# Asking for a group of first-layer results one tile later in passes two and three of a two-layer mixture-of-experts kernel

**Profile.** One profiled execution on the slowest core, in us unless ns is written; L12 is line 12 of the kernel. 1 busy time (PEld: TensorE's weight loads), 2 busy tenths in 40 slices (PEclk: granted clock), 3 DMA queues, 4 the chain that ended last, 5 costly groups with the idle time before them and its releaser, 6 DMA issues.

```text
span 1126.3 us, 30026 instructions
## 1 busy us (share of the span) xinstructions
PE 1057.9 (94%) x7694; PEld 986.5 (88%) x7695; DVE 792.0 (70%) x1433; ACT 562.2 (50%) x1199; POOL 477.9 (42%) x515
## 2 busy tenths in 40 slices
PE   3999799999999999999999999999689889999996
PEld 2779699898999999999999989999579778999996
DVE  8995999999678755455666776555578975665663
ACT  2334255455454345435665544444675545555652
POOL 1000245556445344444454444445344545444551
PEclk9996699999999999999999999999899898999999
DMA  8437433333323323354564333424885634543420
GB/s 258 128 92 231 105 95 115 113 97 111 107 83 93 89 79 115 95 159 149 171 187 127 100 90 92 115 83 123 288 226 163 177 100 128 151 130 105 112 79 17
DMA packets 103578, 143.02 MB, mean 127 GB/s; under 512 B 27245, under 2 KB 81853, under 8 KB 103276
## 3 DMA queue, kind: packets, MB, share of 16 engines
q1 hardware_dynamic: 84700, 99.74, 30.3%
q0 software_dynamic: 18832, 42.74, 13.0%
HBM read 110.74 MB, written 34.40 MB: 129 GB/s over the span
## 4 chain that ended last, share of the span: by engine, by line
PE 75%; DVE 9%; issue 6%; DMA 4%; ACT 2%; DVEq 1%; POOL 1%; ACTq 0%; SPq 0%; POOLq 0%
PE ps_y L2066 19%; PE ps_y L2072 10%; PE ps_h L2003 7%; PE ps_h L2007 6%; PE ps_h L2004 6%; PE ps_h L2010 6%; PE ps_h L1991 4%; PE ps_h L1823 3%; PE ps_y L2093 2%; PE ps_x L1980 2%; PE ps_x L1981 2%; DVE h_lo L1164 1%; DMA out_dram<-y,write_now 1%; DMA row<-in_moe_w_dram 1%; PE ps_y L2099 1%
## 5 line engine op out<-in xcount | busy, mean ns | idle before, releaser
L2066 PE MATMUL ps_y<-w_hl,h_hi 128*128 128x400 f32 (+1 forms) x1296 | 359.5, 361 | 1.1 <-ACT h_hi L1633 0.9
L1164 DVE SCALAR_TENSOR_TENSOR h_lo<-ps_h,h_hi 128x512 fp32r<-128x512 f32 x392 | 250.7, 684 | 149.7 <-ACT h_hi L1633 142.0
L1633 ACT ACTIVATE h_hi<-ps_h 128x512 fp32r<-128x512 f32 x358 | 196.1, 595 | 213.6 <-PE ps_h L1991 139.9
L2072 PE MATMUL ps_y<-w_hl,h_lo 128*128 128x200 f32 (+1 forms) x1296 | 284.6, 260 | 2.4 <-DVE h_lo L1164 2.4
L2066 PEld LDWEIGHTS ps_y<-w_hl,h_hi 128*128 128x128 f32 x1296 | 236.9, 189 | 1.9 <-ACT h_hi L1633 1.4
L2072 PEld LDWEIGHTS ps_y<-w_hl,h_lo 128*128 128x128 f32 x1296 | 228.3, 192 | 4.6 <-DVE h_lo L1164 4.5
L622 POOL DMA_INDIRECT row<-x_rows,read_now x126 | 142.2, 1129 | 186.2 <-issue 121.6
L2003 PE MATMUL ps_h<-xa_hi,w1a_hi 128*128 128x256 f32 x648 | 197.1, 304 | 6.3 <-issue 4.2
L2007 PE MATMUL ps_h<-xa_lo,w1a_hi 128*128 128x256 f32 x648 | 184.9, 285 | 0.7 <-DVE xa_lo L1143 0.6
L2004 PE MATMUL ps_h<-xa_hi,w1a_lo 128*128 128x256 f32 x648 | 183.5, 283 | 0.0
L2010 PE MATMUL ps_h<-xb_hh,w1b_hl 128*128 128x256 f32 x648 | 182.5, 282 | 0.0
(11 more groups left out here) (266 smaller groups left out, 1689.6 us busy)
## 6 DMA issues: line engine op xcount, KB each, us to landing
w_raw<-in_moe_w_dram SPq DMA_DIRECT2D x32, 768.0 KB
w1a_raw<-in_moe_w_dram SPq DMA_DIRECT2D x32, 512.0 KB, 3.5
w1b_raw<-in_moe_w_dram SPq DMA_DIRECT2D x64, 256.0 KB
x_pad<-in_x_dram SPq DMA_DIRECT2D x2, 2688.0 KB, 10.5
x_rows<-tok SPq DMA_DIRECT2D x7, 512.0 KB, 3.3
x_rows<-tok SPq DMA_DIRECT2D x14, 256.0 KB
scaled_rows<-tok SPq DMA_DIRECT2D x14, 256.0 KB, 3.1
scaled_rows<-tok SPq DMA_DIRECT2D x4, 896.0 KB, 7.6
```

The source lines that it names most:

```text
L1164: nc.vector.scalar_tensor_tensor(out=h_lo[:, i * GF:(i + 1) * GF, :], in0=ps_h[:, i, :].rearrange("p (f t) -> p f t", f=GF), scalar=0.0, i ...
L1633: act.activation(h_hi[:, i * GF:(i + 1) * GF, :], ps_h[:, i, :].rearrange("p (f t) -> p f t", f=GF), ACT.Relu).then_inc(h_hi_ready, 1)
L2066: nc.tensor.matmul(first, h_hi[:, i, cols], both_w, start=(i == 0), stop=False)
L2072: last = nc.tensor.matmul(second, h_lo[:, i, cols], high_w, start=False, stop=(i == FC - 1))
```

**Timings so far.**

| | us |
|---|---|
| median of three runs | 1124.25 (1118.5 to 1124.39) |
| the profiled execution, time | 1128.06 |
| its span | 1126.3 |
| PE / DVE / ACT / POOL busy | 1057.9 / 792.0 / 562.2 / 477.9 |
| granted TensorE clock, mean | 0.969 |

**Reference program.**

```python
x = attn_out.reshape(B * S, D)                   # 7168 x 192
# first layer: the two best experts of each token
for e in range(E):
    for k in range(2):
        mask = top2[:, k] == e
        h = np.maximum(x[mask] @ w1[e], 0.0)
        out[mask] += top2_w[mask, k, None] * (h @ w2[e])
# second layer, on the first one's output: the best expert of each token
for e in range(E):
    mask = expert_idx == e
    ye = np.maximum(x[mask] @ w1[e], 0.0) @ w2[e]
    out[mask] = gate_w[mask, None] * ye
```

**Modification.** In tile j of passes two and three SyncE asks for group j, from j = 1 on, where it asked for group j + 1, from j = 0 on. Tile 0 asks for none, and the last group is asked for in tile 13 (p = 1) or tile 3 (p = 2), where it was 12 or 2. What each request waits for is the same: the results of the tile before, and the landing of the group before.

```diff
                 if 1 <= p:
-                    with sp.If(j < TP // COLS[p] - 1):
-                        sp.wait_ge(y_ready, g0 + j + 1)
-                        sp.wait_ge(y_loaded[p - 1], (j + FIRST[p]) * 32)
-                        load_y(p, nc.s_assert_within(j + 1, 1, TP // COLS[p] - 1, skip_runtime_bounds_check_because="j is below the last group"))
+                    with sp.If(j < TP // COLS[p]):
+                        with sp.If(j > 0):
+                            sp.wait_ge(y_ready, g0 + j + 1)
+                            sp.wait_ge(y_loaded[p - 1], j * 32 + (FIRST[p] - 1) * 32)
+                            load_y(p, nc.s_assert_within(j, 1, TP // COLS[p] - 1, skip_runtime_bounds_check_because="j is one of the groups"))
```

**After the run.** New time over old: 0.9947, so faster.

| | before | after |
|---|---|---|
| median, 20 runs each | 1121.84 us (1118.26 to 1128.23) | 1116.27 us (1111.31 to 1121.92) |
| ratio, 95% interval | | 0.9947 [0.9929, 0.9964] |
| profiled execution, its span | 1128.06, 1126.3 us | 1111.96, 1110.2 us |
| PE / DVE / ACT / POOL busy | (page before) | 1047.7 / 792.0 / 562.0 / 479.4 us |

A forecast was written before the change was run, and what follows sets the result against it. It took ScalarE's 8.1 us wait for w1a, with TensorE idle, to bound the third pass's start. Minus 6 to 7, minus 2 and plus 2 to 4 gave minus 4 to 7 us: 1118.0 us, range 1111 to 1125.

The forecast's parts named there:

- The second pass gives nothing: Second pass: TensorE is busy all the time while groups are read back, so asking later changes nothing.
- w1a can be asked for about 6 us earlier, and its wait shrinks by 6 to 7 us: Third pass's start: w1a asked for some 6 us earlier, leaving one or two of ScalarE's 8.1 us: minus 6 to 7.
- The clock stays up, minus 2 us: Third pass's start: TensorE's clock stays up, worth about half of 4.63 busy us at half clock: minus 2 us.
- The shifted last group costs 2 to 4 us in tiles 3 and 4: Third pass: the last group, 1.4 MB, slides into a tile with weights and first stores of sums: plus 2 to 4 us.
- The two wrong terms: Third pass: the clock staying up, minus 2 us, and the last group's shift, plus 2 to 4 us.
- its first term: Third pass's start: the earlier request of w1a shortens ScalarE's wait, minus 6 to 7 us.
- the strongest way to the slower side: Tiles 3 and 4 lose more than tile 1 gains, two waits growing some 6 us each: about 1129 us; slower, 0.08.

**Why the prediction came true, and what in it was wrong.**

**The main cause.** The prediction was 1118.0 us (1111 to 1125), counted from a median of 1124.25 us in three runs: minus 6 to 7 us for an earlier request of the next expert's first weights, minus 2 for a higher clock, plus 2 to 4 for the last group's new place, in sum minus 4 to 7. Measured is minus 5.6. The time went from 1121.84 to 1116.27 us (ratio 0.9947 [0.9929, 0.9964]) because at the start of the third pass the load of the next expert's first weights, w1a, no longer stands behind the read-back of layer-one results. In the old tile 0 SyncE, which issues all plain loads in order, waited for the first group's landing, issued 1.4 MB more, and only then asked for w1a: 9.75 us behind the first group, now 3.95 us. ScalarE needs w1a in tile 1 ahead of the activations that feed TensorE; it waited 8.1 us for it before and 2.3 us after. Tile 1 fell from 17.09 to 11.36 us, by 5.7 us, and all other tiles up to tile 5 together moved by 0.1 us. With the change in the third pass alone the ratio was 0.9944 [0.9915, 0.9973], and in the second pass alone 1.0006 [0.9978, 1.0034].

**"The second pass gives nothing": right.** It took 293.5 us before and 293.6 us after, and TensorE was busy for 97 to 100% of each stretch of it, which left nothing to gain by moving a transfer.

**"w1a can be asked for about 6 us earlier, and its wait shrinks by 6 to 7 us": right, and a little high.** It was 5.8 us earlier, and the wait shrank by 5.8 us. The prediction did not split this between the wait in SyncE and the bytes ahead of w1a, and the runs do not settle it. With the wait alone put back into the changed kernel, tile 1 took 13.51 us, which gives 3.6 of the 5.7 us to the second group's bytes and 2.1 to the wait; but the kernel's time was then 0.9990 [0.9969, 1.0011] of that before, which gives most of the gain to the wait. That the bytes count is seen at w1a itself. With a DMA share of 1.04 from 790 to 795 us before the change, w1a (512 KB) took 6.7 us to land in company of the second group; with that group later and the wait kept, it took 4.1 us. The Trainium skill, page "DMA: Bandwidth & Descriptors", section "Issuing engines are not separate DMA queues", says that DMAs run on the same 16 DMA engines and interleave, whichever engine started them. The trace agrees as far as these two landings go.

**"The clock stays up, minus 2 us": the step that failed in its reasoning.** TensorE did gain about that; the kernel did not. The ends of tile 1, before the change:

```profile
800.70 0.72 PE L2072 MATMUL ps_y<-w_hl,h_lo 128*128 128x192 f32 x5
801.59 0.73 ACT L1694 ACTIVATE y_lo<-ps_y,scales 128x192 f32<-128x192 f32 x2 [1.50 <-PE ps_y L2072]
```

and after it:

```profile
783.31 0.70 PE L2073 MATMUL ps_y<-w_hl,h_lo 128*128 128x192 f32 x5
784.79 1.49 ACT L1519 ACTIVATE w_hl<-w_raw 128x1536 f32 x1 [0.72 <-DMA w_raw<-in_moe_w_dram]
786.18 0.71 ACT L1695 ACTIVATE y_lo<-ps_y,scales 128x192 f32<-128x192 f32 x2
```

TensorE's last matmuls of tile 1 ended 15.9 us behind tile 0's results before (801.42 - 785.49) and 8.2 us now (784.01 - 775.79), 7.7 us less, of which the wait for w1a explains 5.8. But ScalarE is not there at that time: it waits 0.8 us for w1b and 0.7 us for w2, both in company of the second group, and splits w2, and so starts the low results (y_lo, which VectorE needs for the final ones) 2.2 us behind TensorE (786.18), where it was 0.2 us before (801.59). The 2 us ended there: from ScalarE's start on w1a to VectorE's final results tile 1 took 7.7 us before (794.88 to 802.58) and 7.7 us after (779.43 to 787.15). The shortest reading is that the critical engine changed within the tile, from TensorE to ScalarE with its transfers. When the second group was held back until w2 had landed, ScalarE started the low results 0.3 us behind TensorE and tile 1 took 10.04 us, but tile 0 was 1.5 us longer in that execution, so that the part of w1b's and w2's company in this stays argued from the trace, not shown. Nor did the clock stay up: it fell behind the gap at 785 to 790 us, to 0.66 in tile 2. There it costs nothing, since VectorE sets the end of that tile (4.97 of 5 us busy): 10.99 us at 0.66, 11.02 us in an execution at 0.50, and 11.00 us in one with the full clock throughout.

**"The shifted last group costs 2 to 4 us in tiles 3 and 4": wrong.** Tiles 2 to 4 took 33.2 us before and 33.1 us after. Tile 3 grew by 0.6 us, with a wait of 4.23 us for a scatter where it was 3.97, and tile 4 gave 0.7 us back. The DMA engines had no room to spare: their share was 1.00, 1.03 and 1.07 in the three stretches of five us from 800 us on, where it was 0.81, 1.08 and 0.74 from 812 us on, in the same tile before. But the wait for the scatter was there without the group, and the scatter on which the chain hangs in tile 3 took 7.19 us after the change where it took 8.22. Why the fuller engines cost no more is not shown.

The two wrong terms had opposite signs, minus 2 and plus 2 to 4, and nearly cancelled, which was luck; the sum of minus 4 to 7 us held because of that and because its first term was nearly right.

**Why the strongest way to the slower side did not happen.** It would have had each of two waits grow by some 6 us in tiles 3 and 4, and the kernel take 1129 us. In the changed kernel a whole tile, 10 to 12 us, lies between two group requests, and a group has all but landed before the next is due: SyncE waited 0.3 us in all for such a landing from 750 to 850 us, where it was 4.7 us before. Where that fails, the loss is real: with only tile 0's order turned and the groups in their old tiles, SyncE stood 8.2 us for a landing in tile 1, ScalarE waited 6.3 us for w1b, tile 3 took 15.1 us, and the total was that of before (0.9995 [0.9966, 1.0024]). With the weights ahead of the groups in every tile of the third pass, groups still in their old tiles, the ratio was 0.9965 [0.9938, 0.9993]. So what counts is that no bulky transfer still in flight, and no wait for it, is ahead of a weight load; the later tile is one way to that.

**What stays open.** Whether the company of w1b and w2 in tile 1 costs the 2 us for which the trace argues. Whether the wait or the bytes are the larger part of the gain: the total hardly moved with the wait put back (0.9990 [0.9969, 1.0011]), though tiles 0 to 5 of its one profile took 3.6 us less than before. And the spread of several us between executions, which in the profiles lies ahead of the third pass: its start varied by 9.7 us, while the second pass took the same time.

**What to carry to other kernels.**

In a queue that issues in program order, look at what stands between two requests that matter: a wait for the landing of a bulk transfer that nobody needs soon delays every urgent load behind it. Work with slack of a tile or two goes behind the loads of the next tile, and its requests go far enough apart that the wait for the one before is already met. And when a long wait is taken away, read which engine comes next in that very tile, before counting the clock's return as well.

**What was not expected of the hardware.**

A low clock can be free: tile 2 of the third pass took 10.99 us with TensorE at a mean granted clock of 0.66 for five of its microseconds and 11.00 us at 1.00, and in another execution 11.02 us at 0.50, VectorE being the one that ends it. Only with tile 0's order turned did it take 9.91 us, also at 1.00: there VectorE waited 0.70 us for ScalarE's first-choice results and not 1.79. And in two of eight profiles the clock was low, 0.68 and 0.71 over five us, at the start of the third pass's tile 0, which then took 14.6 us and not 13.1; nothing that the kernels do there differs.
